# Spatial weights turned by VectorE, token blocks moved by DMA, and a new order of entry into the last products

### Which function is being tuned?

```python
# attention with a local window and a few global keys, ALiBi-like bias; B=2, H=8, S=768, D=64
x = softmax(q @ k.T * scale + bias, masked) @ v              # then heads joined: [2, 768, 512]
# gated block
h = relu(x @ w_in); u, v = h[..., :512], h[..., 512:]        # w_in [512, 1024]
v_n = (v - mean(v)) / sqrt(var(v) + 1e-6)                    # over the 512 channels
v_s = einsum('ts,bsd->btd', w_spatial, v_n) + b_spatial      # w_spatial [768, 768]
x2 = (u * v_s) @ w_out                                       # w_out [512, 512]
# mixer
u = x2 + (x2.T @ U @ V).T                                    # rank 32 over the 768 tokens
out = u + relu(u @ w_ch1) @ w_ch2                            # 512 -> 2048 -> 512
```

### What was edited?

- In batch 1 `w_spatial` comes as 32x32 blocks, four DMAs for each tile, so that two VectorE calls for each tile (`turn_wsp`) turn it in SBUF. Two tiles are held (`wsp`, `wsp_late`), and two of the split result (`wspT`, `wspT_late`). TensorE's 36 transposes of it in batch 1 are gone; in batch 0 they stay.
- The first four token tiles are turned within 32x32 blocks by one VectorE call each (`turn_rows`) into four staging tiles `u_rows`, during the last `u_v` products. The sync queue then moves the blocks to their place in `uT_first` with 16 SBUF-to-SBUF DMAs for each tile. ScalarE waits for all 64 before it splits the first of them.
- `u_v_late`: the last tile's v half is done ahead of the u halves of the last two tiles.
- `finish`: the first `hidden` stands ahead of `low_rank(1, 4)`.
- The attention's output alternates between two banks for two tiles more (`PAIRED` is 8; before, `NT` = 6).

The diff, cut to its core:

```diff
+PAIRED = (ALONE + NP) // NP
...
+        wspT_end = place[0]
+        place[0] = wspT_at + NT * P * 4
+        wsp_turned = [sb("wsp_turned", [P, NT, P])]
+        assert place[0] == wspT_end
...
+        u_rows = sb("u_rows", [P, TB, CM, TURNS, TURN])
+        assert place[0] == uT_at + CM * TB * P * 4
         uT_first = sb("uT_first", [P, CM, TB * P])
...
+        wspT_late = hi_lo("wspT_late", [P, NT, P])
+        assert place[0] <= hT_end
+        place[0] = hT_at + NT * P * 4
+        wsp_turned.append(sb("wsp_turned_late", [P, NT, P]))
+        place[0] = hT_end
+        wsp_late = sb("wsp_late", [P, S])
...
-            return ps[:, 6 + (tile % 2 if tile < NT else 0), :]
+            return ps[:, 6 + (tile % 2 if tile < PAIRED else 0), :]
...
+        def wsp_blocks(t):
+
+            return (wsp_late if t % 2 else wsp)[:, :].rearrange("p (a k c) -> p a k c", a=TURNS, c=TURN)
+
+        def wspT_of(b, t):
+
+            return wspT_late if b and t % 2 else wspT
...
+        blocks_d = w_sp.rearrange("(i r a) (k y c) -> i y r (a k) c", a=TURNS, r=TURN, y=TURNS, c=TURN)
...
+            for n in range(TB):
+                sp.wait_ge(s["u_blocks"], n + 1)
+                for x in range(TURNS):
+                    for y in range(TURNS):
+                        sp.dma_start(uT_first[y * TURN:(y + 1) * TURN, :, n * P + x * TURN:n * P + (x + 1) * TURN],
+                                     u_rows[x * TURN:(x + 1) * TURN, n, :, y, :]).then_inc(s["u_moved"], 16)
...
+            def load_blocks(t):
+                if t < NT:
+                    for y in range(TURNS):
+                        act.dma_start(wsp_blocks(t)[y * TURN:(y + 1) * TURN, :, :, :].rearrange("p a k c -> p (a k) c"),
+                                      blocks_d[t, y, :, :, :]).then_inc(s[f"blocks_loaded{t % 2}"], 16)
...
                 v_relu(b, t, wide)
                 if t:
                     gv_hi(b, t - 1)
-                u_relu(b, t, wide)
+                if t == NT - 1:
+                    gv_hi(b, t)
+                    u_relu(b, t - 1, wide)
+                if t != NT - 2:
+                    u_relu(b, t, wide)
 
             def wsp_hi(b, t, h, wide):
-                wait(act, "wsp_transposed", b * (2 * NT) + 2 * t + h + 1)
-                act.activation(wspT[0][:, h * HALF:(h + 1) * HALF, :].rearrange("p k n -> p (k n)"),
-                               wsp_ps(h, wide), ACT.Copy).then_inc(s["wspT_hi"], 1)
...
             def uT_hi(tb, j):
                 if j == 0:
                     wait(act, "h1_ps", tb * NF)
-                act.wait_ge(s["u_turned"], tb * TB + j + 1)
+                if tb == 0:
+                    act.wait_ge(s["u_moved"], 16 * TURNS * TURNS * TB)
+                else:
+                    act.wait_ge(s["u_turned"], (tb - 1) * TB + j + 1)
...
             def products(b):
                 for t in range(NT):
                     for h in range(2):
-                        if t + 1 < NT:
+                        if b and t + 2 < NT:
+                            wsp_hi(b, t + 2, h, True)
+                        if b == 0 and t + 1 < NT:
                             wsp_hi(b, t + 1, h, True)
-                    if t + 2 < NT:
+                    if b:
+                        load_blocks(t + 4)
+                    elif t + 2 < NT:
                         load_wsp(t + 2)
                     if t:
                         x2_hi(b, t - 1, True)
                     gT_hi(b, t)
-                    if b and 0 < t <= TB:
-                        uT_hi(0, t - 1)
+                    if b and t < TB:
+                        uT_hi(0, t)
...
+                    elif t + 2 == NT:
+                        load_blocks(0)
                     if a + 2 <= LAST:
                         probs_out(a + 2)
                 x_hi(TILES - 1)
                 x2_hi(0, NT - 1, False)
+                load_blocks(1)
                 relus(1, 0, True)
                 mix_hi(0, False)
                 for t in range(1, NT):
                     relus(1, t, True)
-                gv_hi(1, NT - 1)
+                    if t <= 2:
+                        for h in range(2):
+                            wsp_hi(1, t - 1, h, True)
+                        load_blocks(t + 1)
...
+            def turn_wsp(t):
+
+                dve.wait_ge(s[f"blocks_loaded{t % 2}"], 16 * TURNS * (t // 2 + 1))
+                if t % 2 == 0:
+                    dve.wait_ge(s["mixed"], NT + max(t - 1, 0))
+                elif t > 1:
+                    dve.wait_ge(s["mixed"], NT + t - 1)
+                for h in range(2):
+                    half = slice(h * HALF, (h + 1) * HALF)
+                    dve.transpose(wsp_turned[t % 2][:, half, :].rearrange("p k (r a) -> p a k r", a=TURNS),
+                                  wsp_blocks(t)[:, :, half, :]).then_inc(s["wsp_turned"], 1)
+
             def wsp_lo(b, t, h, wide):
                 dve.wait_ge(s["wspT_hi"], b * (2 * NT) + 2 * t + h + 1)
-                hi, lo = [w[:, h * HALF:(h + 1) * HALF, :].rearrange("p k n -> p (k n)") for w in wspT]
-                dve.tensor_tensor(lo, wsp_ps(h, wide), hi, ALU.subtract).then_inc(s["wspT_lo"], 1)
...
+            def turn_rows(n):
+
+                wait(dve, "u_ready", n + 1)
+                dve.transpose(u_rows[:, n, :, :, :].rearrange("p c y r -> p (c y) r"),
+                              tokens[:, n, :].rearrange("p (m r) -> p m r", r=TURN)).then_inc(s["u_blocks"], 1)
...
             def products(b):
                 for t in range(NT):
                     gate(b, t, True)
-                    for h in range(2):
-                        if t + 1 < NT:
+                    if b and t + 2 < NT:
+                        turn_wsp(t + 2)
+                    if b == 0 and t + 1 < NT:
+                        for h in range(2):
                             wsp_lo(b, t + 1, h, True)
-                    for x in range(2):
-                        if b and t < TB:
-                            turn_tokens(t, x)
+                    if b and 0 < t <= TB:
+                        uT_lo(0, t - 1)
                     if t:
                         x2_lo(b, t - 1, True)
                     gT_lo(b, t)
-                    for x in range(2, TURNS):
-                        if b and t < TB:
-                            turn_tokens(t, x)
-                    if b and t >= 2:
-                        uT_lo(0, t - 2)
+                    for h in range(2):
+                        if b and t + 2 < NT:
+                            wsp_lo(b, t + 2, h, True)
...
                 layer_norm(1, 0)
                 mix_lo(0, False)
                 for t in range(1, NT):
+                    if t <= 2:
+                        turn_wsp(t - 1)
                     if t <= 3:
                         add_low_rank(0, 2 * t - 2)
                         add_low_rank(0, 2 * t - 1)
                     layer_norm(1, t)
+                    if 2 <= t:
+                        turn_rows(t - 2)
+                    if 2 <= t <= 3:
+                        for h in range(2):
+                            wsp_lo(1, t - 2, h, True)
                 gv_lo(1, NT - 1)
...
+            def u_v_late(b, t, wide):
+                for q in (0, 1):
+                    u_v_piece(b, t, q, wide)
+                for q in (2, 3):
+                    if t == NT - 1:
+                        u_v_piece(b, t - 1, q, wide)
+                for q in (2, 3):
+                    if t != NT - 2:
+                        u_v_piece(b, t, q, wide)
...
-                    wait(pe, "xT_lo", tile if tile > NT else tile - 1)
+                    wait(pe, "xT_lo", tile if tile > PAIRED else tile - 1)
...
-                        if t + 1 < NT:
+                        if b == 0 and t + 1 < NT:
                             wsp_transpose(b, t + 1, h, True)
...
+                    if t == 1:
+                        wait(pe, "xT_lo", PAIRED)
                     if t:
                         low_rank(0, t - 1, False)
-                    wsp_transpose(after, (t + 1) % NT, 0, False)
+                    if t + 1 < NT:
+                        wsp_transpose(0, t + 1, 0, False)
                     project(0, t, False)
-                    wsp_transpose(after, (t + 1) % NT, 1, False)
+                    if t + 1 < NT:
+                        wsp_transpose(0, t + 1, 1, False)
                     if a + 2 <= LAST:
...
                 u_v(1, 0, True)
                 low_rank(0, NT - 1, False)
-                wait(pe, "wspT_lo", 2 * NT + 2)
                 wait(pe, "xT_lo", NT + 2)
                 u_v(1, 1, True)
                 for t in range(2, NT):
                         expand(0, 2 * t - 4)
                         expand(0, 2 * t - 3)
                     wait(pe, "xT_lo", TILES)
-                    u_v(1, t, True)
+                    u_v_late(1, t, True)
 
             def hidden(n):
 
             def finish():
                 wait(pe, "u_ready", NT)
                 products(1)
```

(103 more changed lines are left out.)

### What does the profiler show before the change?

One profiled execution on the slowest core, in us unless ns is written; L12 is line 12 of the kernel. 1 busy time (PEld: TensorE's weight loads), 2 busy tenths in 40 slices (PEclk: granted clock), 3 DMA queues, 4 the chain that ended last, 5 costly groups with the idle time before them and its releaser, 6 DMA issues.

```text
span 560.7 us, 7652 instructions
## 1 busy us (share of the span) xinstructions
PE 533.7 (95%) x2728; PEld 418.3 (75%) x2728; DVE 289.5 (52%) x845; ACT 174.3 (31%) x429; POOL 112.0 (20%) x134
## 2 busy tenths in 40 slices
PE   7688999899999999999989999999999999999996
PEld 5455666567777788878768888888888888888884
DVE  5748888857775534689822265523146524011012
ACT  4755665645555533332311101021010102101010
POOL 5884000000000001498389500000000000000000
PEclk8969999989999999999989999999999999999999
DMA  7975454545514000055223100002000002000002
GB/s 179 226 158 130 102 102 105 119 97 130 122 47 129 29 30 0 2 168 161 84 76 112 39 0 1 0 1 75 1 0 2 0 2 75 1 0 1 0 1 79
DMA packets 45835, 36.25 MB, mean 65 GB/s; under 512 B 29504, under 2 KB 39744, under 8 KB 45792
## 3 DMA queue, kind: packets, MB, share of 16 engines
q1 hardware_dynamic: 39776, 19.34, 15.6%
q0 software_dynamic: 3216, 11.63, 6.9%
q10 hardware_dynamic: 2800, 4.72, 2.9%
HBM read 32.54 MB, written 3.15 MB: 64 GB/s over the span
## 4 chain that ended last, share of the span: by engine, by line
PE 80%; DVE 10%; POOL 4%; issue 3%; DMA 2%; ACT 1%; DVEq 0%; POOLq 0%; ACTq 0%
PE ps L1255 66%; PE ps L1228 5%; PE ps L1299 4%; PE ps L1272 4%; DVE uT_first L1051 2%; DMA w_raw<-in_moe_w_in 2%; POOL win_lo L464 2%; DVE pr L923 1%; PE ps L1390 1%; POOL win_hi L462 1%; DVE uT_lo L1058 1%; DVE wspT_lo L1010 1%; DVE sc L907 1%; DVE gv_lo L991 1%; POOL small L486 0%
## 5 line engine op out<-in xcount | busy, mean ns | idle before, releaser
L1176 DVE SCALAR_TENSOR_TENSOR hT_lo<-ps,hT_hi 128x512 fp32r<-128x512 f32 x48 | 33.2, 692 | 171.4 <-ACT hT_hi L773 171.4
L773 ACT ACTIVATE hT_hi<-ps 128x512 fp32r<-128x512 f32 x48 | 28.8, 599 | 228.2 <-PE ps L1255 228.2
L597 ACT ACTIVATE pr<-sc,small 128x256 f32<-128x256 f32 (+1 forms) x96 | 46.2, 483 | 52.2 <-DVE small L907 46.8
L907 DVE CUSTOM_DVE_ANT_0 sc<-ps,bias 128x256 f32<-128x256 f32 (+1 forms) x96 | 35.0, 400 | 22.8 <-PE ps L1272 21.2
L1255 PE MATMUL ps<-win_hi,xT_hi 128*128 128x512 f32 x96 | 40.9, 427 | 0.0
L1051 DVE STREAM_TRANSPOSE ys<-tokens 32x128 f32<-32x128 f32 x128 | 38.7, 302 | 1.8
L1255 PE MATMUL ps<-uT_hi,w1a_hi 128*128 128x512 f32 x96 | 38.0, 396 | 1.0 <-DVE uT_lo L1058 1.0
L1255 PE MATMUL ps<-win_hi,xT_lo 128*128 128x512 f32 x96 | 38.5, 401 | 0.0
L1255 PE MATMUL ps<-win_lo,xT_hi 128*128 128x512 f32 x96 | 38.4, 400 | 0.0
L1255 PE MATMUL ps<-uT_lo,w1a_hi 128*128 128x512 f32 x96 | 38.1, 397 | 0.0
L1255 PE MATMUL ps<-uT_hi,w1a_lo 128*128 128x512 f32 x96 | 38.0, 396 | 0.0
(11 more groups left out here) (154 smaller groups left out, 1096.4 us busy)
## 6 DMA issues: line engine op xcount, KB each, us to landing
w_raw<-in_moe_w_ch POOLq DMA_DIRECT2D x16, 512.0 KB, 4.0
wsp<-in_moe_w_spatial ACTq DMA_DIRECT2D x12, 384.0 KB, 3.7
vn<-in_v SPq DMA_DIRECT2D x12, 256.0 KB, 3.7
out<-ys SPq DMA_DIRECT2D x12, 256.0 KB, 2.2
qk_late<-in_q SPq DMA_DIRECT2D x24, 112.0 KB, 3.5
qk_late<-in_k SPq DMA_DIRECT2D x24, 112.0 KB, 3.7
vp<-in_v SPq DMA_DIRECT2D x10, 224.0 KB, 4.5
w_raw<-in_moe_w_in POOLq DMA_DIRECT2D x4, 512.0 KB, 6.0
```

The lines of the kernel that those rows point to most:

```text
L597: act.activation(pr[:, k % 3, e, 0:w], sc[:, k % 2, e, 0:w], ACT.Exp, bias=nmax[:, k % 2, e:e + 1], scale=-1.0, accum_out=sums[:, k % 3, e ...
L773: act.activation(hT[0][:, n % 2, :], h1_ps(n), ACT.Relu).then_inc(s["hT_hi"], 1)
L907: dve.tensor_tensor_reduce(out=sc[:, k % 2, e, 0:w], in0=scores_ps(k, e)[:, 0:w], in1=bias[:, 2 * p + e, WINDOW - w:WINDOW], scale=-SCALE, ...
L1176: dve.scalar_tensor_tensor(hT[1][:, n % 2, :], h1_ps(n), 0.0, hT[0][:, n % 2, :], ALU.max, ALU.subtract).then_inc(s["hT_lo"], 1)
```

### What were the times without the change?

| | |
|---|---|
| time, median of 3 runs (lowest to highest) | 559.49 us (559.15 to 563.11) |
| the profiled execution, its own time | 562.82 us |
| its span in the profile | 560.7 us |
| TensorE (PE) busy | 533.7 us, 95% |
| VectorE (DVE) busy | 289.5 us, 52% |
| ScalarE (ACT) busy | 174.3 us, 31% |
| GpSimd (POOL) busy | 112.0 us, 20% |
| mean granted TensorE clock | 0.98 |

### What did the forecast say?

The prediction took TensorE to bound the kernel where the change acts, so only work and waits taken off it count. 3.5 us of waits plus 3.3 us of transposes gave 6.8 us, so 552.7 us, range 549.5 to 560.

### What happened to the run time?

The edit cost 1.8% of the run time.

| | before | after |
|---|---|---|
| time, median (lowest to highest) | 559.89 us (559.15 to 563.11, 4 runs) | 570.21 us (569.57 to 571.28, 4 runs) |
| span of the profiled execution | 560.7 us | 569.4 us |
| mean granted TensorE clock | 0.98 | 0.971 |
| TensorE (PE) / VectorE (DVE) busy | 533.7 / 289.5 us | 530.5 / 277.5 us |

The ratio after to before is 1.0182, 95% interval 1.014 to 1.0224: slower by 10.3 us. TensorE and VectorE both have less work, and yet the kernel takes longer.

A forecast was written before the change was run, and what follows sets the result against it.

The forecast's parts named there:

- just in time: Block loads and moves: a weight tile takes 7 us over 16 engines and the moves 18 us, at 35 ns a packet.
- The sentence against the forecast: Packets at 100 ns: weight tile 19 us against 7.5, TensorE stalls some 15 us more, near 567 us; slower by over 1% 0.14.
- VectorE's 19 us: VectorE loses 64 calls of 302 ns, about 19 us, off the path, and gains some 16 larger ones, mostly in u_v.
- 3.5 us of waits: TensorE's idle on VectorE from the last u_v products, removed: x_lo 1.6 us, uT_lo 1.0, gv_lo 0.9.
- 3.3 us of transposes: Six groups of six TensorE transposes removed, some 0.65 us each; one hides behind the first gate, five give 3.3 us.
- the first one's was foreseen: At the first gate, one removed group of transposes, some 0.65 us, hides and becomes a wait, so it gains nothing.
- The wait for gv_lo, 0.9 us: TensorE's wait before the mixing, covered by the v half moved forward, with 5.4 us of u products then between.
- the second output bank: The attention's output bank added by the change, counted as nothing in the forecast time.
- the prediction's price: One transpose group holds TensorE 0.57 us and the matmul behind takes 0.31 instead of 0.23 us: some 0.65 us a group.

### Why was the prediction wrong?

The prediction was 552.7 us, range 549.5 to 560; the kernel took 570.2 us.

**Main cause.** The four token tiles are moved by 64 DMAs from one queue, whose issues take 0.60 us each and start 0.67 us apart: 42 us, from 218.8 to 261.0 us. ScalarE must have all 64 before it splits the first tile, since the staging tiles lie where it writes, and it asks for them in its first turn of the products, at 242 us. It stands for 20.9 us, and with it the copy of x2 that TensorE needs next. TensorE waits 17.8 us and then runs for 6.0 us at the lower of its two clock levels, 1.2 instead of 2.4 GHz (a matmul every 0.43 us instead of 0.227), which costs 2.8 us more. With nothing changed but the place of that wait and of the splits that follow it, now at the end of the fifth turn, the kernel took 551.95 us instead of 570.21; the 64 issues ran as before, from 217.5 to 260.5 us.

**The step that failed: "just in time".** The prediction priced the moves by their packets, 8192 at 35 ns over 16 engines, 18 us. That number did not bind, and it was too high: by the shares of the profile after, such a packet took about 18 ns. The term left out was the issue on the queue, 64 times 0.67 us. The trace before could have told it: each of its 48 late query and key loads holds the same queue for 0.432 us (median). With half as many DMAs for the same packets an issue took 0.61 us, the last one began at 245.2 us and not 261.0, and the kernel took 557.7 us. The sentence against the forecast had the right outcome (stalls of some 15 us, 567 us) for a wrong reason: 100 ns packets. The Trainium skill, page "DMA: Bandwidth & Descriptors", section "Issuing engines are not separate DMA queues", says that the time a sequencer takes to initiate a DMA is usually small beside the DMA itself. Here a single issue took 0.60 us against 2.3 us to landing (median; 1.8 at least). But the issues follow one another, one every 0.64 us, while their landings overlap, so over 64 moves the issues set the time.

**A second step: where the wait stands.** The prediction set 18 us of moves against the time until they are used, and did not look at where ScalarE first asks for them (242 us). What stood behind that wait in ScalarE's order came late with it: x_hi at 266.8 us, which TensorE was waiting for. Landed at 262.8 us, the moves were 21 us late for ScalarE; TensorE, in the kernel with the late wait, uses the first moved tile at 278 us.

**VectorE's 19 us were called off the path.** They are not, once `w_spatial` is turned there as well. With the tokens turned on VectorE again and the rest of the change kept, VectorE needed 10.0 to 14.1 us for each of four tiles against TensorE's 7.8, TensorE waited 9.7 us for gates there, and the kernel took 568.7 us. So the rest of the change needs the moves, at least as it stands.

**The gains: near in sum, partly by luck.** The prediction took 3.5 us of waits and 3.3 us of transposes off, 6.8 us. With the late wait the kernel was 7.7 us faster than the one before (551.95 against 559.64 us), but not for these reasons alone. The stretch from mixing to the first hidden took 48.4 us (229.59 to 277.99) against 52.6 before, 4.2 us less. By the prediction's terms it should have lost about 6.5: the 3.5 us of waits, four groups of transposes at 0.65 us that are not hidden, and 0.45 us of low_rank that moved behind it. The transposes did go. The waits did not: in the kernel before, TensorE waited 4.3 us in this stretch (the 3.5 and 0.8 for gates), and with the late wait 4.2 us. Those for x_lo and uT_lo ahead of the first hidden are gone, but gT_lo (0.9) and x_lo of the first tile (0.8) are new, the gates cost 1.6 us instead of 0.8, and gv_lo still costs 0.9. Of the gates, the first one's was foreseen (0.19 us became 0.84 where the transposes had hidden it). Five groups of transposes (3.3 us), 0.1 us of waits and the 0.45 us of low_rank make 3.8 of the 4.2 us; 0.4 stays unassigned.

Two causes of the new waits are visible in the traces; no run tests either alone. ScalarE issues the four block loads of a tile for 2.8 us in a row (237.31 to 240.12 us with the late wait), and gT_hi stands behind them; x_hi of the first tile stands behind the next four (245.34 to 248.01 us). And `wspT_lo` now reads two operands in SBUF, where one was in PSUM. VectorE and GpSimd in the kernel with the late wait (timelines, start us, us):

```profile
257.19 4.17 DVE L1100 TENSOR_TENSOR wspT_lo<-wsp_turned,wspT_hi 128x384 fp32r<-128x384 f32 x2
261.28 0.74 DVE L1108 SCALAR_TENSOR_TENSOR gated<-ps,small,gu 128x512 f32<-128x512 f32 x1
...
266.34 1.02 DVE L1100 TENSOR_TENSOR wspT_late_lo<-wsp_turned_late,wspT_late_hi 128x384 fp32r<-128x384 f32 x2
```

```profile
258.35 2.59 POOL L483 TENSOR_TENSOR w2a_lo<-w_raw,w2a_hi 128x1024 fp32r<-128x1024 f32 x1
```

Two calls took 4.17 us across a GpSimd subtraction of 2.59 us, and 1.02 us clear of one; the gate behind the long pair came late and TensorE waited 0.74 us for it. From PSUM the call took 0.54 to 0.58 us in all 24 cases of the kernel before. The Trainium skill, page "SBUF — State Buffer", section "SBUF: two separate sides", states that a VectorE operation with two SBUF inputs and a GpSimd operation that reads SBUF lock each other out for the whole instruction. The trace agrees: GpSimd's subtraction began at 258.35 us, the longer call at 258.62, and that call, 2.74 us, lasted until 261.36, 0.4 us behind GpSimd's end.

**The wait for gv_lo, 0.9 us, did not move**, although the last v half was done 2.7 us earlier. VectorE used that up: its statistics of the last tile began at 229.00 us in the kernel after, 1.9 us before the mixing (230.90), as at 233.13 us against 235.02 before. It had become the slower engine of this stretch, with 3.5 us for a tile (225.46 to 229.00) against 2.7 us of v half. And the last gv_lo took 2.1 us in both, where the ones ahead of it took 0.68: it reads two operands in SBUF, and here too a GpSimd subtraction lay across it (232.28 to 234.74 us in the kernel after, with gv_lo from 233.18 to 235.29). Moving the v half did not touch that.

**Counted as nothing: the second output bank, and the clock behind short waits.** Between a product near 103 us and the first `u_v` of batch 1 the time fell from 96.8 us (103.72 to 200.50) to 94.2 us (102.14 to 196.34), 2.6 us. The wait of 2.0 us for xT_lo is gone, with 1.0 us of it turning up at pT. In the kernel before, six matmuls behind that wait took 2.43 us instead of 1.41. The sixth group of transposes (196.32 and 199.43 us, about 0.65 us by the prediction's price) lay in this stretch too, so the 2.6 us are about 1.0 of waiting, 1.0 of clock and 0.65 of transposes. With the second bank alone taken away from the kernel with the late wait, the trace got 1.0 us longer here, and the slow clock did not come back. The waits of 2.6 us before the first hidden had cost a slow clock too: its 12 matmuls and those of the projection and the next hidden, 36, took 10.09 us before against 8.2 at 0.227 us. That 1.9 us, less the 0.45 us of low_rank, agrees with the 1.4 us won behind the first hidden. The remaining 1.6 us that the profiled spans differ by ahead of 103 us I count as scatter: the kernel after and the one with the late wait are the same program up to there, and they reach this product at 102.14 and 100.86 us.

### What carries over to other kernels?

Price many small DMAs by their count on the issuing queue before pricing their bytes: here 0.6 us each, whether 16 or 32 KB. Then ask which engine is the first to wait for them, and what stands behind that wait in its order: 43 us of issues held nothing up where the wait stood late, and cost 18 us of the kernel's time where it stood early. Before work is moved to an engine, sum its turn beside the bottleneck's turn (10.0 us or more against 7.8 here), also for a part that looks free alone.

### What did the runs show that I had not expected?

- The issue of a DMA between SBUF tiles took 0.601 us for 128 packets of 128 bytes and 0.611 us for 256; a block load of 768 packets from HBM took 0.67 us on ScalarE's queue, and there it holds ScalarE's own work.
- TensorE fell to the lower of its two clock levels after waits of quite different length: matmuls came 0.43 us apart after 17.8 us, and also after 1.56 and 1.00 us with 0.7 us of work between them (288.74 to 291.72 us, before). A wait of 2.0 us, ended at 113.4 us, brought it in the kernel before (granted clock 0.52 from 116 to 118 us). The same wait, ended at 111.1 us, did not in the kernel with one bank and the late wait.
- A low-part subtraction of 128x384 took 0.54 to 0.58 us with one operand in PSUM, and 0.52 to 2.74 us with both in SBUF; it was long where a GpSimd subtraction lay across it.
